# Attention's first unit: GpSimd adds four corrections, VectorE the last bank

## The edit

For unit 0 of each job, three additions on GpSimd (`sum_of_first`) form the sum of the first four corrections in `u`, in the order of GpSimd's work right after `low_part(prep, 1)`. `sum_of_deltas` of unit 0 keeps one identity matmul, for the fifth correction, and the last product is added to it in PSUM as before. VectorE, and no longer ScalarE, then adds that bank to `u`, between the two `complement` steps of the preparation. Unit 1 keeps its five identity matmuls and its copy on ScalarE. Semaphore `u_out` now tells that `u` is ready.

```diff
+            def sum_of_first(job, n):                                      # GpSimd
+                if job:
+                    hf, c = job
+                    at = gs(HG * hf)
+                    gp.wait_ge(sg["d_out"][0], count("d_out", job, n + 1))
+                    if n > 1:
+                        gp.wait_ge(sj["u_sum"], count("u_sum", job, n - 1))
+                    nc.gpsimd.tensor_tensor(u[:, at, 0:D], delta[:, 0, at, :] if n == 1 else u[:, at, 0:D], delta[:, n, at, :],
+                                            ALU.add).then_inc(sj["u_sum"], 1)
...
                 low_part(prep, 1)
+                sum_of_first(solve, 1)
+                sum_of_first(solve, 2)
+                sum_of_first(solve, 3)
                 keys_to_transpose(following, 0)
...
-            def update_out(job, i):                                        # ScalarE
...
+            def update_out(job):
+                if job:
+                    hf, c = job
+                    act.wait_ge(sg["d_mm"][1], count("d_mm", job, REFINE))
+                    nc.scalar.activation(u[:, gs(HG * hf + 1), 0:D], heads(d_bank(1)[:, 0:H * D], D), ACT.Copy
+                                         ).then_inc(sg["u_out"][1], 1)
...
                 large_out(prep, 0, 1)
-                update_out(solve, 0)
                 large_out(prep, 1, 1)
...
+            def update_out(job):                                           # VectorE
+                if job:
+                    hf, c = job
+                    at = gs(HG * hf)
+                    dve.wait_ge(sj["u_sum"], count("u_sum", job, DELTAS - 2))
+                    dve.wait_ge(sg["d_mm"][0], count("d_mm", job, REFINE))
+                    nc.vector.tensor_tensor(u[:, at, 0:D], u[:, at, 0:D], heads(d_bank(0)[:, 0:H * D], D), ALU.add
+                                            ).then_inc(sg["u_out"][0], 1)
...
                 complement(prep, 0, 0)
+                update_out(solve)
                 complement(prep, 1, 0)
...
                     pe.wait_ge(sg["d_out"][i], count("d_out", job, DELTAS))      # TensorE, sum_of_deltas
-                    for n in range(DELTAS):
+                    first = DELTAS - 1 if i == 0 else 0
+                    for n in range(first, DELTAS):
                         nc.tensor.matmul(d_bank(i)[:, 0:H * D], ident_h[:, :],
-                                         delta[:, n, gs(HG * hf + i), :].rearrange("c h d -> c (h d)"), start=n == 0,
+                                         delta[:, n, gs(HG * hf + i), :].rearrange("c h d -> c (h d)"), start=n == first,
                                          stop=False, skip_group_check=True)
...
-                    pe.wait_ge(sg["d_out"][i], count("d_out", job, REFINE))      # state_change and new_output
+                    pe.wait_ge(sg["u_out"][i], count("u_out", job, 1))
```

More of the change, by code:

```diff
@@ L85, in delta_rule_attention @@
         by_half = "k_in q_in v_in b_in".split()
-        by_job = dict(squared=1, b_copied=1, norm_step=3, rooted=1, vb=1, trans_mm=4, trans_out=4, small_dve=SMALL_STEPS,
+        by_job = dict(u_sum=DELTAS - 2, squared=1, b_copied=1, norm_step=3, rooted=1, vb=1, trans_mm=4, trans_out=4, small_dve=SMALL_STEPS,
                       small_act=SMALL_STEPS)
@@ L90, in delta_rule_attention @@
                         large_out=LARGE_STEPS + 1, w_out=LARGE_STEPS, large_x=1, sum_mm=REFINE, rb=REFINE, d_mm=REFINE,
-                        d_out=REFINE, kv_mm=1, state=1, y_mm=1, y_out=1)
+                        d_out=DELTAS, u_out=1, kv_mm=1, state=1, y_mm=1, y_out=1)
         jobs_before = dict(norm_step=1, vb=2, kb=2, trans_mm=1, l_lo=1, off_out=1, large_out=1, rb=2, kv_mm=2, state=2, y_out=1)
@@ L419, in delta_out @@
                                          ).then_inc(sg["d_out"][i], 1)
-            def update_out(job, i):
+            def update_out(job):
                 if job:
                     hf, c = job
-                    act.wait_ge(sg["d_mm"][i], count("d_mm", job, REFINE))
-                    nc.scalar.activation(u[:, gs(HG * hf + i), 0:D], heads(d_bank(i)[:, 0:H * D], D), ACT.Copy
-                                         ).then_inc(sg["d_out"][i], 1)
+                    act.wait_ge(sg["d_mm"][1], count("d_mm", job, REFINE))
+                    nc.scalar.activation(u[:, gs(HG * hf + 1), 0:D], heads(d_bank(1)[:, 0:H * D], D), ACT.Copy
+                                         ).then_inc(sg["u_out"][1], 1)
             def result_out(job, i):
@@ L468, in phase @@
                 large_out(prep, 1, 2)
-                update_out(solve, 1)
+                update_out(solve)
                 transposed(following, 1)
@@ L872, in new_output @@
                     g = HG * hf + i
-                    pe.wait_ge(sg["d_out"][i], count("d_out", job, REFINE))
+                    pe.wait_ge(sg["u_out"][i], count("u_out", job, 1))
                     pe.wait_ge(sg["p_ready"][i], count("p_ready", job, 1))
```

## The program it belongs to

```python
# batch 4, heads 8, sequence 768, head size 48
for t in range(S):
    kt, vt, bt = (k_n[:, :, t], v[:, :, t], beta[:, :, t, None])
    y[:, :, t] = np.einsum('bhd,bhde->bhe', q[:, :, t], state)
    v_old = np.einsum('bhde,bhd->bhe', state, kt)
    state = state + bt[:, :, :, None] * np.einsum('bhd,bhe->bhde', kt, vt - v_old)
...
h = np.maximum(x @ moe_w_in, 0.0); x = (s * h * h + b) @ moe_w_out       # 3072 x 384, 2048 wide
out[mask] = gate_w[mask, None] * (np.maximum(x[mask] @ w1[e], 0.0) @ w2[e])   # for each expert e
```

## Where the time went without the edit

| what | before |
|---|---|
| time, median of 3 runs | 1033.67 us (1031.49 to 1034.43) |
| profiled execution: its time, its span | 1034.73 us, 1032.4 us |
| TensorE busy (matmuls) | 985.6 us, 95% of the span |
| VectorE, ScalarE, GpSimd busy | 562.9, 477.2, 339.1 us |
| one phase in the steady part, 150.00 to 178.56 us: its length, TensorE busy | 28.56 us, 28.37 us |
| the same phase: VectorE, ScalarE, GpSimd busy | 20.39, 19.17, 17.36 us |
| identity matmuls of `sum_of_deltas` (line 829) | 120, from 62.7 to 384.4 us |

### Profiler output for the unedited kernel

One profiled execution on the slowest core, in us unless ns is written; L12 is line 12 of the kernel. 1 busy time (PEld: TensorE's weight loads), 2 busy tenths in 40 slices (PEclk: granted clock), 3 DMA queues, 4 the chain that ended last, 5 costly groups with the idle time before them and its releaser, 6 DMA issues.

```text
span 1032.4 us, 26564 instructions
## 1 busy us (share of the span) xinstructions
PE 985.6 (95%) x10935; PEld 852.2 (83%) x10935; DVE 562.9 (55%) x1075; ACT 477.2 (46%) x986; POOL 339.1 (33%) x302
## 2 busy tenths in 40 slices
PE   3799999999999978999999999999999999999997
PEld 2699999999999866887887878878878799898996
DVE  3577777767667655644353343443547456456524
ACT  2566666666666524433343333333435445333423
POOL 4566655665665741011020020200201823122302
PEclk9699999999999999999999999999999999999999
DMA  7323323333330422110010010100105331553141
GB/s 151 67 63 74 69 60 77 85 85 84 73 75 17 141 79 70 62 58 4 1 62 0 0 61 0 61 0 0 61 1 183 123 122 62 184 183 127 65 154 46
DMA packets 132747, 74.61 MB, mean 72 GB/s; under 512 B 78712, under 2 KB 124160, under 8 KB 132640
## 3 DMA queue, kind: packets, MB, share of 16 engines
q1 hardware_dynamic: 130240, 68.35, 23.7%
q10 hardware_dynamic: 2400, 4.72, 1.2%
HBM read 58.70 MB, written 14.35 MB: 71 GB/s over the span
## 4 chain that ended last, share of the span: by engine, by line
PE 56%; ACT 2%; DVE 2%; issue 1%; ACTq 0%; DMA 0%; DVEq 0%; SPq 0%
PE m_out L1702 29%; PE m_hid L1702 25%; DVE m_act_r L1573 1%; ACT m_x_f L1345 1%; PE m_out L1724 1%; PE m_out L1734 0%; DVE m_g_lo L1576 0%; ACT m_g_hi L1326 0%; DVE m_early_weights L1598 0%; DVE m_early_weights L1441 0%; DMA m_sb_col<-in_moe_b_dram 0%; ACT m_act_r L1323 0%; ACT m_early_weights L1300 0%; ACT m_early_weights L1364 0%; ACTq L1347 0%
## 5 line engine op out<-in xcount | busy, mean ns | idle before, releaser
L1573 DVE SCALAR_TENSOR_TENSOR m_act_r<-m_act_r,m_sb_col 128x512 f32<-128x512 f32 x96 | 81.0, 844 | 135.1 <-ACT m_act_r L1323 134.9
L1267 POOL TENSOR_TENSOR m_early_weights<-m_raw,m_early_weights 128x384 fp32r<-128x384 f32 x56 | 61.3, 1100 | 200.8 <-ACT m_early_weights L1361 200.1
L1253 POOL TENSOR_TENSOR m_sq<-m_x_f 128x512 f32<-128x512 f32 x18 | 20.1, 1132 | 314.5 <-ACT m_x_f L1345 313.7
L1323 ACT ACTIVATE m_act_r<-m_hid 128x512 f32<-128x512 f32 x96 | 57.1, 594 | 131.8 <-PE m_hid L1702 131.8
L1326 ACT ACTIVATE m_g_hi<-m_act_r,m_sb_col 128x512 fp32r<-128x512 f32 x96 | 69.5, 724 | 104.8 <-DVE m_act_r L1573 104.8
L1576 DVE SCALAR_TENSOR_TENSOR m_g_lo<-m_act_r,m_sb_col,m_g_hi 128x512 fp32r<-128x512 f32 x96 | 72.1, 751 | 76.1 <-ACT m_g_hi L1326 76.1
L616 DVE TENSOR_TENSOR a_resid_b<-a_vb,a_solve 128x384 bf16<-128x384 f32 x144 | 78.5, 552 | 55.8 <-PE a_solve L843 31.1
L1702 PE MATMUL m_out<-m_early_weights,m_g_hi 128*128 128x384 f32 x400 | 103.8, 340 | 4.1 <-DVE m_g_lo L1603 4.1
L1702 PE MATMUL m_hid<-m_ex_hi,m_early_weights 128*128 128x512 f32 (+1 forms) x336 | 105.6, 378 | 0.0
L1702 PE MATMUL m_out<-m_g_hi,m_early_weights 128*128 128x512 f32 x288 | 97.3, 392 | 2.5 <-DVE m_g_lo L1576 2.3
L1702 PE MATMUL m_hid<-m_x_hi,m_early_weights 128*128 128x512 f32 x288 | 97.1, 398 | 2.7 <-DVEq L1421 2.7
(11 more groups left out here) (226 smaller groups left out, 2396.2 us busy)
## 6 DMA issues: line engine op xcount, KB each, us to landing
m_raw<-in_moe_w_dram SPq DMA_DIRECT2D x56, 384.0 KB, 6.8
a_b_rows<-in_beta_dram SPq DMA_DIRECT2D x48, 128.0 KB, 3.3
a_k_raw<-in_k_dram SPq DMA_DIRECT2D x24, 192.0 KB, 3.1
a_q_raw<-in_q_dram SPq DMA_DIRECT2D x48, 96.0 KB, 2.7
a_v_raw<-in_v_dram SPq DMA_DIRECT2D x24, 192.0 KB, 3.8
xT_scratch<-a_y_T SPq DMA_DIRECT2D x48, 96.0 KB, 2.2
m_x_raw<-xT_scratch SPq DMA_DIRECT2D x6, 768.0 KB, 4.3
x2T_scratch<-m_x_f ACTq DMA_DIRECT2D x6, 768.0 KB, 3.5
```

What stands on the lines that cost most here:

```text
L1253: nc.gpsimd.tensor_tensor(sq[:, min(k, 1), :], x2_f[:, k, :], x2_f[:, k, :], ALU.mult).then_inc(s["x2_sq"], 1)
L1267: nc.gpsimd.tensor_tensor(w1_part(1, f), w1_raw[:, :, c], f32(w1_part(0, f)), ALU.subtract).then_inc(e["w1_lo_ready"], 1)
L1323: nc.scalar.activation(act_r[:, f % RING, :], hid[f % RING][:, :], ACT.Relu).then_inc(s["relu_ready"], 1)
L1573: nc.vector.scalar_tensor_tensor(out=rr, in0=rr, scalar=sb_col[:, 0:1], in1=rr, op0=ALU.mult, op1=ALU.mult).then_inc(s["sq_ready"], 1)
```

## A guess before measuring

TensorE was taken to bound the steady phases: 0.65 us freed per phase, 0.3 to 0.35 us left after the residual wait, 11 or 12 times, some 4 us in all, giving 1029.6 us, within 1025.5 to 1033.5.

## On the chip

Change in run time: +0.62%.

The kernel became slower: 1040.52 us (median of 5 runs, 1039.04 to 1042.22) against 1033.71 us before (5 runs beside it), a ratio of 1.0062 with a 95% interval of 1.0049 to 1.0075. The prediction was 1029.6 us.

What follows compares the result with a forecast made beforehand.

Steps and rivals of the forecast that it cites:

- The gain of TensorE: Steady phases: four fewer identity matmuls free 0.65 us per phase on TensorE, 7.8 us in all if nothing gives way.
- the wait for VectorE's last residual: Read of the old state: waits for unit 0's residual until near 178.15, leaving 0.3 to 0.35 us gain per phase.
- The bound: Steady phases: TensorE bounds them, busy 28.37 of 28.56 us, so work leaving its order shortens the phase.
- The moved work should hide: Steady phases: GpSimd's additions (2.5 us) fit its 2.91 us idle, VectorE's addition (0.55 us) fits its 0.78 us wait.
- The additions themselves: GpSimd, after the low part: three additions estimated at 0.83 us each, by an equally large operation.
- The stronger rival: GpSimd's chained additions of 1.1 us or more delay keys 0.5 us, stretch VectorE's spread; about 1037 us; slower: chance 0.09.

## Review

### Why the prediction was wrong

The forecast was 1029.6 us, faster; measured were 1040.52 us, slower by 0.62% (0.49 to 0.75%), an outcome that had been given a chance of 0.09. The main cause is that GpSimd's additions and some of VectorE's instructions exclude each other, above all the spread of the small blocks, a VectorE product with both its inputs in SBUF on which TensorE's next step waits. The ten steady phases took 29.27 us each where they had taken 28.58 us, 6.9 us in all, and 0.3 us less per phase had been forecast. When the third addition was made to wait until that spread was done, with the first two in earlier idle time of GpSimd, a phase took 28.28 us.

- **The gain of TensorE was sized right.** Four identity matmuls at 0.16 us give 0.65 us per phase, of which all but 0.3 to 0.35 us was to be lost to the wait for VectorE's last residual, whose bank the read of the old state overwrites. In the run in which no addition met the spread of unit 0, with all else of the change in place, the read started 0.94 to 0.98 us after the small step that follows the identity matmul, in place of 0.64 us, right behind the residual (177.27 and 177.22 us in one phase). So some 0.3 us were lost as forecast, and a steady phase took 28.28 us, 0.28 us less than the 28.56 us before. The bound and the size of this term hold.
- **"The moved work should hide" is the step that failed.** It fitted each engine's new work into that engine's idle time, GpSimd's three additions into a gap of 2.91 us and VectorE's one into 0.78 us, and never asked in its sum what VectorE does while GpSimd adds. In that gap VectorE makes the spread on which TensorE is about to wait. After the change the spread took 1.20 us in place of 0.68 us, ended 0.55 us after the first addition, and TensorE stood still for 0.44 us before its first large step and again before the read of the old state, which came 1.49 us after the small step and not 0.94 to 0.98 us. VectorE's step of the norms, on only 16 columns, went from 0.17 to 0.89 us beside the third addition, and with it the inverse norms and the keys came late. The Trainium skill states this rule (SBUF — State Buffer, section "Who interferes with whom"): a VectorE instruction with two SBUF inputs contends with a GpSimd instruction that reads SBUF, and so does one in a 2-port mode; the one that comes second is blocked for the whole instruction of the other. The trace agrees: the spread (two SBUF inputs) ended 0.55 us after the addition, while the residual, with one input in PSUM, kept its 0.54 us beside an addition. The step of the norms has one tensor input; which mode it ran in, no row tells.
- **The additions themselves were mis-sized too, but less.** 0.83 us was estimated; alone an addition took 0.91 to 0.92 us, and 1.18 us where it met VectorE.
- **The stronger rival was half right.** It had additions of 1.1 us or more that make the keys late and stretch the spread, 1037 us. Both happened, but the mere length of GpSimd's chain is not what costs. With two of the additions moved to an earlier idle time, GpSimd waited 2.33 us before the keys, and the phase still took 28.80 us and the kernel 1036.06 us. When the third addition also waited for the spread, so that GpSimd worked later and not less, the phase fell to 28.28 us and the kernel to 1031.55 us, 0.28% (0.14 to 0.42%) faster than before. The other 0.47 us, between 29.27 and 28.80 us, are two waits of TensorE in the trace of the change, 0.23 us for a VectorE product behind the late norms and 0.22 us for the keys. Before the keys GpSimd had ended its additions and waited 0.40 us for the inverse norms. With the norms in time the keys would have been there 0.40 us earlier, by an estimate from these rows, about when TensorE needed them. No run held back the third addition for the norms alone, so this split rests on the rows.
- **The end of the attention was not looked at.** The forecast multiplied a steady phase by 11 or 12. In the last job GpSimd waits for each correction before it adds it, and behind these additions stand its splits for the dense layer, which cut that layer's inputs and weights into a high and a low part. They began at 376.86 in place of 356.10 us, and the dense stage started 7.71 us after the last change of the state in place of 2.72 us. With the last job alone given back to TensorE this was 2.73 us again, and the kernel took 1036.18 us, 4.3 us less than with the change (by the ratios to the kernel before, 1.0012 and 1.0062, some 5 us).
- **An unforeseen gain hid this in the sum.** From the last scaled values to the last change of the state the attention took 36.59 us in place of 42.27 us. Before, GpSimd's splits ran beside VectorE's two spreads of the large blocks, and this pair took 4.98 us; after the change the splits came later, and the pair took 1.29 us. TensorE had waited up to 2.66 us behind the pair, and its mean granted clock was then 0.59 of full speed from 368.31 to 372.31 us, that is, in good part the lower level of 1.2 GHz; after the change it stayed at full speed there. The pair is not the whole of the gain. With the last job given back to TensorE the splits met the pair again, which took 2.56 us, and yet the stretch took 36.91 us. A further 1.27 us of it before the change was a wait of TensorE ahead of the pair, for which the trace names no cause and which no other run has. What makes up the 5.7 us stays open.

With both remedies, the additions out of the way of the spread of unit 0 and none for the last job, the kernel took 1026.63 us, 0.73% (0.54 to 0.93%) faster than before. By the traces 2.9 us of this come up to the last scaled values, the gain that was forecast at some 4 us, and 5.3 us in the last two phases, which the forecast did not have; 0.9 us are lost behind them. So the idea of the change was worth having and its place in GpSimd's order was not, but most of the final gain is not the one it was made for.

### What to carry to other kernels

Before work is moved to GpSimd, read off the trace what VectorE runs in that gap: an instruction with both inputs in SBUF that the critical engine is waiting for must not meet it, and idle time on GpSimd alone isn't enough. A wait that starts the GpSimd work after that instruction can make the kernel faster: here one such wait took it from 1036.06 to 1031.55 us. And look at the last iteration by itself: work that hides in the steady state may stand ahead of the next stage's preparation there.

### What the runs showed of the hardware

The instruction that comes first loses nothing, and the other waits for it. The first addition took 0.92 us while the spread stood behind it, as it does alone, and the spread ended 0.55 us after the addition in two kernels (180.41 and 179.86 us; 179.08 and 178.53 us), having taken 1.20 us in place of 0.68 us. It works both ways: the second addition, due at 180.00 while the spread ran until 180.41, took 1.18 us in place of 0.91 us. Before the change, VectorE's pair of spreads of the large blocks took 4.98 us in place of 1.29 us beside GpSimd's splits of up to 3.77 us each. The loss didn't follow the size of the VectorE instruction: one of 16 columns lost 0.72 us, more than the 1,024 columns of the spread (0.52 us). In the profile the loss appears as busy time of the instruction that waited, not as idle time before it.
